# Sums of the probabilities on 64 rows, turned and spread by VectorE, and three groups in an earlier period, in an attention and two-layer feed-forward kernel

**Profiler page.** One profiled execution on the slowest core, in us unless ns is written; L12 is line 12 of the kernel. 1 busy time (PEld: TensorE's weight loads), 2 busy tenths in 40 slices (PEclk: granted clock), 3 DMA queues, 4 the chain that ended last, 5 costly groups with the idle time before them and its releaser, 6 DMA issues.

```text
span 912.8 us, 15363 instructions
## 1 busy us (share of the span) xinstructions
PE 893.2 (98%) x5609; PEld 829.3 (91%) x5609; DVE 502.2 (55%) x1008; ACT 501.9 (55%) x997; POOL 204.4 (22%) x198
## 2 busy tenths in 40 slices
PE   8987999999999999999999999999999999999997
PEld 6765999999999999999999999999999998999996
DVE  4466884554544536331113588576576576576564
ACT  4555764454545445421232688566666566566664
POOL 8653452434333434210434000000000000000000
PEclk9989999999999999999999999999999999999999
DMA  5866522323223232101410600200200200200000
GB/s 133 203 163 148 160 56 78 79 73 86 53 80 77 68 93 54 53 26 59 154 61 9 238 1 1 70 1 1 69 0 0 69 0 0 69 0 0 35 1 36
DMA packets 53078, 58.31 MB, mean 64 GB/s; under 512 B 26146, under 2 KB 36619, under 8 KB 53019
## 3 DMA queue, kind: packets, MB, share of 16 engines
q1 hardware_dynamic: 52874, 57.45, 22.6%
q10 hardware_dynamic: 144, 0.07, 0.0%
HBM read 38.34 MB, written 9.51 MB: 52 GB/s over the span
## 4 chain that ended last, share of the span: by engine, by line
PE 86%; DVE 6%; ACT 4%; issue 2%; DMA 2%; SPq 1%; POOL 0%; POOLq 0%; ACTq 0%; DVEq 0%
PE M_ps L699 8%; PE M_ps L701 8%; PE M_ps L700 8%; PE S_ps L788 4%; PE S_ps L787 4%; PE S_ps L786 4%; PE O_ps L764 3%; PE O_ps L762 3%; PE O_ps L763 3%; PE M_ps L764 3%; PE M_ps L762 3%; PE M_ps L763 3%; PE M_ps L709 3%; PE M_ps L711 3%; PE M_ps L710 3%; PE S_ps L601 3%
## 5 line engine op out<-in xcount | busy, mean ns | idle before, releaser
L699 PE MATMUL M_ps<-x,w_h 128*128 128x288 f32 x576 | 171.3, 297 | 1.1 <-DVE x L847 1.1
L701 PE MATMUL M_ps<-x,w_h 128*128 128x288 f32 x576 | 169.6, 294 | 0.0
L700 PE MATMUL M_ps<-x,w_l 128*128 128x288 f32 x576 | 169.6, 294 | 0.0
L699 PEld LDWEIGHTS M_ps<-x,w_h 128*128 128x128 f32 x576 | 108.1, 188 | 3.1 <-DVE x L847 1.4
L819 DVE TENSOR_REDUCE neg_max<-S_ps 128x1 fp32r<-128x192 f32 (+4 forms) x160 | 71.1, 483 | 71.4 <-PE S_ps L601 71.2
L700 PEld LDWEIGHTS M_ps<-x,w_l 128*128 128x128 f32 x576 | 108.2, 188 | 0.1
L701 PEld LDWEIGHTS M_ps<-x,w_h 128*128 128x128 f32 x576 | 108.1, 188 | 0.0
L1113 ACT ACTIVATE away<-rest 128x384 f32<-128x384 f32 x96 | 50.5, 526 | 98.9 <-DVE rest L928 98.9
L1207 POOL TENSOR_TENSOR h_l<-h_f,h_h 128x288 fp32r<-128x288 f32 x48 | 39.7, 828 | 223.0 <-ACT h_h L1046 223.0
L858 DVE TENSOR_TENSOR m_tmp<-M_ps,m_tmp 128x288 f32<-128x288 f32 x48 | 22.0, 457 | 120.0 <-PE M_ps L701 119.8
L1028 ACT ACTIVATE pt_h<-T_ps 128x448 fp32r<-128x448 f32 (+1 forms) x88 | 44.2, 502 | 74.5 <-PE T_ps L649 74.0
(11 more groups left out here) (121 smaller groups left out, 2273.1 us busy)
## 6 DMA issues: line engine op xcount, KB each, us to landing
qk_hl<-qk_hm SPq DMA_DIRECT2D x64, 144.0 KB, 2.5
qk_raw<-qT SPq DMA_DIRECT2D x32, 144.0 KB, 3.1
qk_raw<-kT SPq DMA_DIRECT2D x32, 144.0 KB, 3.4
w_raw<-w SPq DMA_DIRECT2D x12, 384.0 KB, 4.8
inv_b<-inv_d SPq DMA_DIRECT2D x16, 288.0 KB, 3.8
y_d<-y_out SPq DMA_DIRECT2D x32, 144.0 KB, 1.8
y_raw<-y_d SPq DMA_DIRECT2D x6, 768.0 KB, 4.7
out<-o_out SPq DMA_DIRECT2D x18, 256.0 KB, 2.2
```

Of the source, the lines that this page charges most:

```text
L699: mm(o, w_h, x_h, start=k == 0, stop=False)
L700: mm(o, w_l, x_h, start=False, stop=False)
L701: last = mm(o, w_h, x_l, start=False, stop=k == KM - 1)
```

**Old kernel.**

| | us |
|---|---|
| measured time, median of 3 (914.63 to 916.16) | 915.23 |
| span of the profiled execution | 912.8 |
| TensorE matmuls busy | 893.2 (98%) |
| TensorE weight loads busy | 829.3 (91%) |
| VectorE busy | 502.2 (55%) |
| ScalarE busy | 501.9 (55%) |
| GpSimd busy | 204.4 (22%) |

**Computes.**

```python
def _attn_ref(q, k, v):                      # 4 batches, 8 heads, 576 positions, width 64
    scores = scale * np.matmul(q, k.transpose(0, 1, 3, 2))
    mask = block_i >= block_j                # blocks of 64 positions
    scores = np.where(mask, scores, -1000000000.0)
    scores = scores - np.max(scores, axis=-1, keepdims=True)
    attn = np.exp(scores)
    attn = attn / (np.sum(attn, axis=-1, keepdims=True) + 1e-09)
    return np.matmul(attn, v)

def reference(...):
    x = attn_out.transpose(0, 2, 1, 3).reshape(2304, 512)
    h = np.maximum(np.maximum(x @ w1, x @ w2), x @ w3)       # 512 -> 768, three experts
    y = h @ w_out                                            # 768 -> 512
    h2 = y @ w_in                                            # 512 -> 2048
    return (h2 * np.cos(h2)) @ w_out2                        # 2048 -> 512
```

**Change tried.** O_ps gets 128 rows: V is followed by 64 columns of ones instead of one, so rows 64 to 127 all hold the sums. VectorE transposes these 64 rows in squares of 32x32 into inv_b, takes one column of each square (32 rows x 18 squares, for both heads of a pair 128 rows), adds 1e-9, inverts, and transposes the broadcast inverses back, which spreads them over the rows. The transfers of sums and inverses and their DRAM tensor are gone. ScalarE puts the two heads of a pair on the two halves of o_f, and VectorE normalises a pair in one product on 128 rows. The normalising steps come three periods after the scores instead of four to six. Period 10 becomes a full one with three groups, and three groups fewer are left for the end; the loads and splits of the weights stand one period earlier, and head 9 uses the banks of the full periods.

```diff
 T_BANK = {"1": 0, "2": 1, "3": 0, "4": 1}
-ROOMY = 10
+ROOMY = 9
 ROOMY_BANK = {"1": 0, "2": 1, "3": 2, "4": 3}
-N_WHOLE = ROOMY
+N_WHOLE = 10
 VALUES = {"A": (3, 0), "B": (4, 1), "C": (2,), "D": (5, 6)}
...
-LAG = {"x1": 1, "x2": 1, "x3": 1, "x4": 1, "vA": 2, "vB": 2, "vC": 2, "vD": 2, "take": 2, "sum": 2, "inv": 3, "inv_out": 3,
-       "inv_in": 4, "norm0": 5, "norm1": 4, "norm_high": 4, "norm_low": 4, "split": -1, "load": -1, "load_v": 0, "split_v": 1}
-
-FIRST_LAST = H - 1
-LAG["inv_soon"] = 3
-LAG = {"full": LAG, "bare": dict(LAG, sum=3, norm0=6, norm1=5, norm_high=5, norm_low=5)}
+LAG = {"x1": 1, "x2": 1, "x3": 1, "x4": 1, "vA": 2, "vB": 2, "vC": 2, "vD": 2, "take": 2, "sums": 2, "inv": 3, "spread": 3,
+       "norm": 3, "norm_high": 3, "norm_low": 3, "split": -1, "load": -1, "load_v": 0, "split_v": 1}
+
+LAG = {"full": LAG, "bare": LAG}
 PE_PERIOD = {
 DVE_PERIOD = {
-    "bare": ["s1", "s0", "norm1", "s4", "inv", "norm0", "x1", "x2", "x3", "x4", "W1", "norm_low", "W2"],
-    "full": ["s0", "inv", "norm1", "norm0", "x1", "s1", "norm_low", "G1", "x2", "s4", "x3", "G3", "W1", "G2",
+    "bare": ["s1", "s0", "inv", "spread", "s4", "norm", "x1", "x2", "x3", "x4", "W1", "norm_low", "W2", "sums"],
+    "full": ["inv", "spread", "norm", "s0", "x1", "s1", "norm_low", "x2", "sums", "G1", "s4", "x3", "G3", "W1", "G2",
              "x4", "W2"],
 ACT_PERIOD = {
-    "bare": ["W1", "x1", "x2", "x3", "m", "x4", "W2", "norm_high", "take"],
+    "bare": ["W1", "x1", "x2", "x3", "norm_high", "m", "x4", "W2", "take"],
     "full": ["W1", "x1", "x2", "norm_high", "take", "G1", "x3", "split", "G3", "m", "x4", "W2", "G2"],
...
 SP_PERIOD = {
-    "bare": ["load", "copy_k", "W1", "sum", "copy_q", "W2", "load_v", "inv_out", "m", "inv_soon", "inv_in"],
-    "full": ["inv_in", "load", "G1", "sum", "inv_out", "copy_q", "W1", "load_v", "W2", "copy_k", "G3", "m", "G2"],
+    "bare": ["load", "copy_k", "W1", "copy_q", "W2", "load_v", "m"],
+    "full": ["load", "G1", "copy_q", "W1", "load_v", "W2", "copy_k", "G3", "m", "G2"],
 }
-G_SLOTS = [0] * 11 + [5, 5, 5, 6, 5, 5, 5, 5] + [6, 5, 6, 5, 6, 5, 6, 5] + [6, 5, 6, 5, 5, 5, 5, 5, 5]
+G_SLOTS = [0] * 10 + [3, 5, 5, 5, 6, 5, 5, 5, 5] + [6, 5, 6, 5, 6, 5, 6, 5] + [6, 5, 6, 5, 5, 5, 5, 5, 5]
 N_PERIODS = len(G_SLOTS)
...
 LATER = 16
-W_SPLIT = {8: (0,), 9: (1, 2), 10: (3, 4, 5), 11: (6, 7, 8, 9, 10), 12: (11, 12, 13, 14, 15, 16),
-           13: (17, 18, 19, 20, 21, 22, 23)}
-W_LOADS = {3: (0,), 4: (1,), 5: (2,), 6: (3,), 7: (4,), 8: (5,), 9: (6, 7), 10: (8, 9), 11: (10, 11, 12, 13),
-           12: (14, 15, 16, 17)}
+W_SPLIT = {7: (0,), 8: (1, 2), 9: (3, 4, 5), 10: (6, 7, 8, 9, 10), 11: (11, 12, 13, 14, 15, 16),
+           12: (17, 18, 19, 20, 21, 22, 23)}
+W_LOADS = {2: (0,), 3: (1,), 4: (2,), 5: (3,), 6: (4,), 7: (5,), 8: (6, 7), 9: (8, 9), 10: (10, 11, 12, 13),
+           11: (14, 15, 16, 17)}
 assert len(PIECES) == N_IN + KF2
...
         v_at = place[0]
-        v_s = sb("v_s", [P, 2, NT, 2 * D + 1], F32R)
-
-        v_raw = sb("v_raw", [P, 2, NT, D + 1])
+        v_s = sb("v_s", [P, 2, NT, 3 * D], F32R)
+
+        v_raw = sb("v_raw", [P, 2, NT, 2 * D])
         pt_at = place[0]
         pt = [(pt_h, pt_l), (x_idle[:, 0:PT_COLS], x_idle[:, PT_COLS:2 * PT_COLS])]
-        o_f = sb("o_f", [P, 4, S])
-        m_t = o_f[3 * P // 4:3 * P // 4 + NT, :, 0:P]
-        inv_b = sb("inv_b", [P, 2 * S])
+        o_f = sb("o_f", [P, 2, S])
+        m_t = sb("m_t", [NT, 2, P])
+        inv_b = sb("inv_b", [P, S])
+        inv_squares = inv_b[:].rearrange("p (b i) -> p b i", i=SQUARE)
         after = place[0]
-        v_pairs = [sb("v_even", [P, 2, NT, D + 1], at=v_at), v_raw]
+        v_pairs = [sb("v_even", [P, 2, NT, 2 * D], at=v_at), v_raw]
         whole = [sb("whole0", [P, PT_COLS], at=pt_at), sb("whole1", [P, PT_COLS], at=x_at + 8 * KM * S)]
...
         H_ps = [O_ps[:, 0:TC], O_ps[:, BANK:BANK + TC], M_ps[:, 0:TC], M_ps[:, BANK:BANK + TC]]
-        inv_d = nc.dram_tensor("inv_d", (N_MAIN // 2, 2 * S), F32, kind="Internal").ap()
-
         ident_in_sem, ident_set = sem("ident_loaded"), sem("ident_set")
         m_loaded = [sem("m_loaded%d" % n) for n in range(2)]
-        sum_loaded = [sem("sum_loaded%d" % n) for n in range(2)]
         v_loaded = [sem("v_loaded%d" % n) for n in range(2)]
         w_loaded = [sem("w_loaded%d" % n) for n in range(N_WIDE + KF1 + LATER)]
-        inv_stored, inv_loaded = sem("inv_stored"), [sem("inv_loaded%d" % n) for n in range(2)]
         y_stored = [sem("y_stored%d" % m) for m in range(KM)]
...
                              ).then_inc(w_loaded[3 * half + j], 16)
-            def sum_in(n):
-                pair = n // 2
-                sp.wait_ge(o_taken, n + 1)
-                sp.dma_start(sums[0:D, pair % 2, :], o_f[D:D + 1, n % 4 - 1:n % 4 + 1, :]).then_inc(sum_loaded[pair % 2], 16)
-
-            def inv_out(n):
-                pair = n // 2
-                sp.wait_ge(inverted, pair + 1)
-                sp.dma_start(inv_d[pair, :].rearrange("(p c) -> p c", p=D), inv_sum[0:D, pair % 2, :]).then_inc(inv_stored, 16)
-
-            def inv_in(n):
-                pair = n // 2
-                sp.wait_ge(inv_stored, 16 * (pair + 1))
-                if pair >= 1:
-                    sp.wait_ge(x_normed, 2 * pair)
-                sp.dma_start(inv_b[0:D, :], inv_d[pair:pair + 1, :].partition_broadcast(D)).then_inc(inv_loaded[pair % 2], 16)
-
             def store_y(g):
...
                     maxima(n)
-                elif name == "sum" and n % 2:
-                    sum_in(n)
-                elif name == "inv_out" and n % 2:
-                    inv_out(n)
-                elif (name == "inv_in" and n % 2 and n != FIRST_LAST) or (name == "inv_soon" and n == FIRST_LAST):
-                    inv_in(n)
                 elif name == "weights":
...
                         pe.wait_ge(o_taken, n)
+                        pe.wait_ge(sums_turned, n)
                 for i in VALUES[s]:
...
                     if n < N_WHOLE:
-                        last = mm(O_ps[0:D + 1, o:o + m], v_of(n)[:, j, :], whole[n % 2][:, PT_AT[i]:PT_AT[i] + m], start=first, stop=end)
+                        last = mm(O_ps[:, o:o + m], v_of(n)[:, j, :], whole[n % 2][:, PT_AT[i]:PT_AT[i] + m], start=first, stop=end)
                         continue
-                    mm(O_ps[0:D + 1, o:o + m], v_t[:, 0:D + 1], high, start=first, stop=False)
-                    mm(O_ps[0:D, o:o + m], v_t[:, D + 1:], high, start=False, stop=False)
-                    last = mm(O_ps[0:D + 1, o:o + m], v_t[:, 0:D + 1], low, start=False, stop=end)
+                    mm(O_ps[:, o:o + m], v_t[:, 0:2 * D], high, start=first, stop=False)
+                    mm(O_ps[0:D, o:o + m], v_t[:, 2 * D:], high, start=False, stop=False)
+                    last = mm(O_ps[:, o:o + m], v_t[:, 0:2 * D], low, start=False, stop=end)
                 last.then_inc(valued[s], 1)
...
                 last.then_inc(maxed[s], 1)
+            def turn_sums(n):
+                half = D * (n % 2)
+                dve.wait_ge(valued["D"], n + 1)
+                V.transpose(inv_b[half:half + D, :], O_ps[D:P, O_AT:O_AT + S]).then_inc(sums_turned, 1)
+
             def inverse(n):
                 pair = n // 2
-                dve.wait_ge(sum_loaded[pair % 2], 16 * (pair // 2 + 1))
-                V.tensor_scalar(sum_eps[0:D, :], sums[0:D, pair % 2, :], 1e-9, None, ALU.add).then_inc(summed, 1)
+                dve.wait_ge(sums_turned, n + 1)
+                V.tensor_scalar(sum_eps[:], inv_squares[:, :, 0], 1e-9, None, ALU.add).then_inc(summed, 1)
                 dve.wait_ge(summed, pair + 1)
-                V.reciprocal(inv_sum[0:D, pair % 2, :], sum_eps[0:D, :]).then_inc(inverted, 1)
+                V.reciprocal(inv_sum[:], sum_eps[:]).then_inc(inverted, 1)
+
+            def spread(n):
+                pair = n // 2
+                dve.wait_ge(inverted, pair + 1)
+                V.transpose(inv_squares, inv_sum[:].unsqueeze(2).broadcast_to([P, S // SQUARE, SQUARE])).then_inc(inv_spread, 1)
             def turn(n, s):
...
             def normalise(n):
-                half, pair = D * (n % 2), n // 2
-                dve.wait_ge(inv_loaded[pair % 2], 16 * (pair // 2 + 1))
-                if n >= 2:
+                pair = n // 2
+                dve.wait_ge(inv_spread, pair + 1)
+                dve.wait_ge(o_taken, n + 1)
+                if pair > 0:
                     dve.wait_ge(x_lowed, pair)
-                V.tensor_tensor(x_f[half:half + D, :], o_f[0:D, n % 4, :], inv_b[0:D, S * (n % 2):S * (n % 2 + 1)],
-                                ALU.mult).then_inc(x_normed, 1)
+                V.tensor_tensor(x_f[:], o_f[:, pair % 2, :], inv_b[:], ALU.mult).then_inc(x_normed, 1)
             def normalise_low(n):
...
                     inverse(n)
-                elif name == "norm%d" % (n % 2):
+                elif name == "sums":
+                    turn_sums(n)
```

(29 more changed lines are left out.)

**After the run.** Change in run time: +2.0%.

The kernel after the change takes 932.35 us (931.46 to 933.5, 4 runs) against 915.69 us of the kernel before in the same comparison: ratio 1.0196, 95% interval 1.0176 to 1.0217. It is 16.7 us slower, where 908 us was forecast.

What follows compares the result with a forecast made beforehand. TensorE was taken to bound the full periods, and the chain of inverses to cause idle time in the bare ones. About half of 14 us lost there should return: 915.2 - 7.2 = 908 us, 903 to 913 in 8 of 10 cases.

Steps and rivals of the forecast that it cites:

- a plain gain of what TensorE leaves unused in period 10: Moving three groups to period 10 gains only TensorE's unused time there; ScalarE and VectorE, half busy in full periods, have room.
- The wider weights: Value matmuls: wider value weights change the load, not the columns streamed; cost expected at most 1 us.
- half of 14 us: Bare stage, 40 to 90 us: of 9.1 us TensorE idle and about 5 us low clock, about half should return.
- the chain of transfers for sums and inverses: Bare periods: idle time bears its marks, TensorE waiting 4.0 us for O_ps eviction and 3.7 for row maxima; change removes it.
- GpSimd's wait for raw k: Bare periods: GpSimd waits 7.3 us for raw q and k, whose loads stand behind the inverse transfers on SyncE.
- 0.6 us a head: VectorE's added work per head, from transposition and spread against two products turned into one; disappears behind TensorE in full periods.
- The half-busy VectorE: Full periods: TensorE sets the time, busy 40.00 of 40.00 us; VectorE and ScalarE, half busy, have room.
- The way to a slower kernel: VectorE, busy 9.87 of 10 us at 120 to 130 us, falls behind; TensorE waits; 918 us, slower given 0.05.

**Why the prediction was wrong.**

**The main cause of the outcome: where the chunk boundaries fell, 9.0 us.** The prediction took the move of three groups of the feed-forward layer for a plain gain of what TensorE leaves unused in period 10. It moved every later group three places through the periods as well. Each chunk of 22 groups ends its projections with a product on VectorE, whose low part, made by GpSimd, the output layer needs 2 us later; this product now came, every fourth period, behind a block in which VectorE inverts, spreads and multiplies a pair of heads and transposes the sums. TensorE waited 11.6 us in six waits for the low part, against 1.8 us in one before; behind one of them the granted clock was 0.53 for 3 us and 0.90 for another 3, which is 1.7 us more. With the groups of period 11 cut from five to two, so that the boundaries stand where they were, the kernel took 923.3 us instead of 932.35 and had no such wait; 9.0 us of difference also lie between heads 13 and 29, where both have the same number of groups (242.4 us in the kernel after, 233.4). With the boundaries left and only VectorE's products put ahead of its low parts and of the transposition, the kernel took 925.8 us: four of the six waits fell from 2.0 to 0.5 us. The other two, 1.7 and 2.0 us long and behind the last period, stayed, as a split of w_in on GpSimd stands ahead of the low part there. The ratios of both runs (up to 1.0125 and 1.0153) lie clear of that of the change (1.0176 and more).

**The wider weights cost 6.0 us, not at most 1.** The step said that wider value weights change the load and not the columns streamed. But the load shows where few columns are streamed: behind the third of the three matmuls of a part with 64 or 128 columns the next one starts after 0.11 us instead of 0.06, and behind the first of the 320 columns that follow the part of 64 after 0.23 us instead of 0.18. The kernel before with nothing but 128-column value weights for heads 10 to 31 took 920.25 us against 914.23 us (ratio 1.0042 to 1.0089). The trace has 0.22 us a head, 4.8 us in all. The Trainium skill's page "TensorE: Matmul & The Clock Gate", section "LDWEIGHTS (loading the stationary operand)", gives a load as its columns divided by 1.2, in ns; estimated from that, 128 columns take 107 ns and 65 take 54. The measured 0.11 and 0.06 us behind the third matmul agree; behind the first of a part with 64 or 128 columns, which has 128 columns of weights as well, only 0.05 to 0.06 us are seen. Heads 0 to 9 got wider weights too. That was not run alone, but in the traces a head's 14 value matmuls there take about 0.2 us longer (3.27 us instead of 3.03 to 3.06), by estimate 2 us in all.

**The bare periods did not give back half of 14 us.** The step said that the chain of transfers for sums and inverses held the first eleven periods, and that half of the idle time and low clock between 40 and 90 us, 14 us, would return. The waits for the transfers are gone. With the sums transposed by VectorE but the groups, loads and splits where they stood before, that stretch did lose about half (5.4 us idle and 1.7 us by the clock, instead of 9.1 and 5). But from 20 to 40 us, where the kernel before lost nothing, TensorE was now idle for 1.8 us, 1.6 of them a wait for row maxima, and the clock of 0.91 took as much again; and the periods themselves grew. Head 9's result was evicted at 89.0 us, against 86.7 us before, and the kernel took 925.4 us. A bare period in which nothing waited had lasted 5.8 us and now lasts 6.2 to 6.4, of which the wider weights are 0.2. The transfers ran beside the engines; the transposition (0.79 us a head) stands in VectorE's order between one head's values and the next head's row maxima. Doubled in the bare periods, it stretched the shortest of them to 7.1 us and the kernel to 928.9 us. GpSimd's wait for raw k, which the prediction put down to the inverse transfers ahead on the same queue, did not go away either: 7.3 us before, 10.0 after, and 16.8 with the loads where they were and the inverse transfers gone. What holds these loads was not found.

**VectorE's added work is larger and does not disappear in the full periods.** The prediction put it at 0.6 us a head; VectorE is busy 27.8 us longer (530.0 instead of 502.2), 0.87 us a head. The half-busy VectorE was read as free. One more transposition per head in the full periods, 17 us of busy time, cost 4.7 us (925.4 to 930.1 us), since it delayed products that TensorE waits for (7.4 us instead of 3.2). The intervals of the two times' ratios just overlap; the 16 heads from 13 to 29 took 236.8 us instead of 233.4.

**What held.** The transposition took 786 ns (0.7 to 0.8 forecast). The way to a slower kernel was named rightly, VectorE falling behind with splits and transpositions so that TensorE waits before values and groups: the waits are there, 3.5 us at 106 to 109 us among them. Its price of 918 us and its chance were far too small, and it missed the shift of the boundaries.

The account, in medians: 11.2 us for the transposed sums alone, of which 6.0 for the wider weights of heads 10 to 31; about 2 us back for filling period 10 (not resolved by the intervals); 9.0 us for the boundaries. That is 18 us, against 16.7 measured; the times come from different comparisons. The 5 us left in the transposed sums are the wider weights of heads 0 to 9, about 2 us by the estimate above, and VectorE's longer order. The profiled executions show where that order costs: from head 9 to head 13, where VectorE also splits weights, the transposed sums add 3.2 us and the wider weights of heads 10 to 31 alone none; from head 13 to head 29 they add 5.1 us, of which the wider weights are 3.4.

**What to carry to other kernels.**

When work is moved between the periods of a software pipeline, write down what stands ahead of each item that the busiest engine needs at once, for every later period: a shift of three slots can turn a hidden dependency into a wait in each cycle, though no engine has more to do. An engine that is half busy has no free time at the moment its result is due; a transfer that takes several microseconds beside the engines can be cheaper than 0.8 us in the order of an engine. And count the weight columns of a matmul that streams few columns: with 64 or 128 streamed columns, 128 weight columns instead of 65 nearly doubled the time to the next matmul in one place of three here.

**What the runs showed of the hardware.**

- A 32x32-square transposition by VectorE of 64x576 from PSUM took 786 ns and one of 128x576 from a broadcast SBUF operand 778 ns, hardly more than the 753 ns of a reduction of 576 columns. Twice the rows, from another memory, took the same time.
- With value weights of 128 columns instead of 65, the pace of matmuls that stream 64, 128 or 192 columns fell behind the third of three (0.11 us between starts instead of 0.06 to 0.09); matmuls that stream 256 and 320 columns (0.12 and 0.15 us) kept theirs, but for the one behind a part of 64 columns (0.23 us instead of 0.18).
- The same subtraction of 128x512 on VectorE took 0.68 us at the median and 1.45 us each in a row of three beside GpSimd's subtractions.
- After a wait of 2.0 us in a stretch in which TensorE had been busy throughout, the granted clock was 0.53 from 319 to 322 us; behind the four other such waits from 197 to 515 us it stayed at 1.00.
